# Attention loads without stored zeros, zero halves written on chip, and the first weight load moved later

### What does this kernel compute?

```python
for t in range(S):
    cur = np.einsum('bhd,bhe->bhde', u[None] * kt, vt)
    y[:, :, t] = np.einsum('bhd,bhde->bhe', rt, state + cur)
    state = w[None, :, :, None] * state + np.einsum('bhd,bhe->bhde', kt, vt)
...
for e in range(E):                      # x: 3072 x 384, F = 1024
    h = np.maximum(x @ w1[e], 0.0)
    out += p[:, e:e + 1] * (h @ w2[e])
...
h = x @ w_in                            # 384 -> 2048
return (h * np.cos(h)) @ w_out          # 2048 -> 384
```

### Which lines change?

Memory holds three blocks a group instead of five: keys by time, r, keys by channel. The two blocks of r are loaded from r itself, each as a DMA of 64 partitions (128 KB), and the halves without data are set to zero once on chip: for the first buffer by GpSimd and VectorE, for the second by GpSimd, for the third by VectorE, for the fourth by ScalarE. A buffer is then filled by four DMAs, of which those of the keys by time and r's blocks wait only for `quad`. `k_mix` is cleared over three of its four parts, and `quad` multiplies over 112 partitions instead of 128. The blocks lie head by head, each with its four batches. The first load of `w_raw` moves from before the loop to the chunk before the last.

```diff
-            def load_rk(c, q, free=False):
+            def load_heads(c, q, landed):
+                for rows, head in ((slice(0, HP), FIRST_HEAD), (slice(HP, 128), SECOND_HEAD)):
+                    sp.dma_start(rk[q][rows, head, :], rk_groups[4 * c + q, R_T, rows, :]).then_inc(landed, 16)
...
                     sp.wait_ge(quad_done, 4 * c + q - Q + 1)
                     sp.sem_inc(passed_sp, 1)
+                sp.dma_start(rk[q][:, K_T, :], rk_groups[4 * c + q, K_T, :, :]).then_inc(rk_in[q], 16)
+                load_heads(c, q, rk_in[q])
+                if not free:
                     sp.wait_ge(r_st_done, 2 * (4 * c + q - Q + 1))
...
-                sp.dma_start(rk[q][:, :, :], rk_groups[4 * c + q, :, :, :].rearrange("z p f -> p z f")
+                sp.dma_start(rk[q][:, R_T:K_N + 1, :], rk_groups[4 * c + q, R_T:K_N + 1, :, :].rearrange("z p f -> p z f")
...
-            sp.dma_start(rk[0][:, FRONT, :], first[:, FRONT, :]).then_inc(front_in, 16)
-            sp.dma_start(rk[0][:, BACK, :], first[:, BACK, :]).then_inc(rk_in[0], 16)
+            load_heads(0, 0, front_in)
+            sp.dma_start(rk[0][:, K_T, :], rk_groups[0, K_T, :, :]).then_inc(front_in, 16)
+            sp.sem_inc(rk_in[0], 32)
+            for z in (R_T, K_N):
+                sp.dma_start(rk[0][:, z, :], rk_groups[0, z, :, :]).then_inc(rk_in[0], 16)
...
+            with sp.Fori(0, NC - 2) as c:
+                attention_block(c, False)
             sp.dma_start(w_raw[:, :], w_up[0, :, :]).then_inc(w_in, 16)
-            with sp.Fori(0, NC - 1) as c:
-                attention_block(c, False)
+            attention_block(NC - 2, False)
...
-            nc.gpsimd.memset(k_mix[:, :, :], 0.0).then_inc(cleared, 1)
+            nc.gpsimd.memset(rk[0][0:HP, SECOND_HEAD, :], 0.0).then_inc(cleared, 1)
+            pool.wait_ge(cleared, 1)
+            nc.gpsimd.memset(k_mix[:, 0:QUAD - 1, :], 0.0).then_inc(cleared, 1)
...
+            pool.wait_ge(cleared, 3 + NL)
+            nc.gpsimd.memset(rk[1][0:HP, SECOND_HEAD, :], 0.0).then_inc(heads_clear, 1)
+            pool.wait_ge(heads_clear, 1)
+            nc.gpsimd.memset(rk[1][HP:128, FIRST_HEAD, :], 0.0).then_inc(heads_clear, 1)
+            pool.wait_ge(heads_clear, 2)
             pool.wait_ge(tables, 1)
...
+                if clear:
+                    for head, rows in ((FIRST_HEAD, slice(HP, 128)), (SECOND_HEAD, slice(0, HP))):
+                        nc.scalar.activation(rk[3][rows, head, :], half_pi[rows, 0:1].broadcast_to([HP, TB]),
+                                             ACT.Copy, scale=0.0).then_inc(heads_clear_a, 1)
...
             nc.vector.memset(a_sb[1][:, 0:B, :], 0.0).then_inc(cleared_dve, 1)
+            nc.vector.memset(rk[0][HP:128, FIRST_HEAD, :], 0.0).then_inc(cleared_dve, 1)
...
+                if clear:
+                    nc.vector.memset(rk[2][0:HP, SECOND_HEAD, :], 0.0).then_inc(heads_clear_dve, 1)
+                    nc.vector.memset(rk[2][HP:128, FIRST_HEAD, :], 0.0).then_inc(heads_clear_dve, 1)
...
-                            last = nc.tensor.matmul(scores[rows, a, :, :, s], k_mix[:, s, at_col:at_col + HC],
-                                                    r[:, a, :, m, s], start=True, stop=True)
+                            last = nc.tensor.matmul(scores[rows, a, :, :, s], k_mix[0:PR, s, at_col:at_col + HC],
+                                                    r[0:PR, :, a, m, s], start=True, stop=True)
```

More of the change, by code:

```diff
@@ L123, in build @@
         rings = at[0]
-        r_sc = [sb(f"r_sc{i}", [128, B, 2, C // 2]) for i in range(RING)]
+        r_sc = [sb(f"r_sc{i}", [128, 2, B, C // 2]) for i in range(RING)]
         k_sc = [sb(f"k_sc{i}", [128, B, C]) for i in range(RING)]
@@ L145, in build @@
         state = sb("state", [128, Q, B, D])
-        r_late = sb("r_late", [128, B, 2, C // 2])
+        r_late = sb("r_late", [128, 2, B, C // 2])
         k_sc += [sb(f"k_sc{i}", [128, B, C]) for i in range(RING, 2 * NL)]
@@ L181, in build @@
         ps_acc = [ps[:, 2:5, :], ps[:, 5:8, :]]
[L184 to L187, removed]
+        K_T, R_T, K_N = 0, 1, 2
+        FIRST_HEAD, SECOND_HEAD = 3, 4
+        BLOCKS = slice(3, 5)
+        FRONTS = 3
+        LOADS = 4
         consts_in = sem("consts_in")
@@ L204, in build @@
         cleared_dve = sem("cleared_dve")
+        heads_clear = sem("heads_clear")
+        heads_clear_a = sem("heads_clear_a")
+        heads_clear_dve = sem("heads_clear_dve")
         wu_in = sem("wu_in")
@@ L262, in by_head @@
         def by_head(q):
-            return rk[q][:, BLOCKS, :].rearrange("p z f -> p (z f)").rearrange("p (a h c) -> p a h c", a=B, h=2)
+            return rk[q][:, BLOCKS, :].rearrange("p h (a c) -> p h a c", a=B)
         def unused(t, b):
@@ L333, in load_down @@
                 sp.dma_start(w_raw[:, :], w_dn[u, :, :]).then_inc(w_in, 16)
-            first = rk_groups[0, :, :, :].rearrange("z p f -> p z f")
-            sp.dma_start(rk[0][:, FRONT, :], first[:, FRONT, :]).then_inc(front_in, 16)
-            sp.dma_start(rk[0][:, BACK, :], first[:, BACK, :]).then_inc(rk_in[0], 16)
+            load_heads(0, 0, front_in)
[3 more added lines that the diff above has]
+                sp.dma_start(rk[0][:, z, :], rk_groups[0, z, :, :]).then_inc(rk_in[0], 16)
             sp.dma_start(ident_sb[:, :], ident).then_inc(consts_in, 16)
@@ L389, in _ @@
             pool.sem_inc(gated_lo, TILES * UNITS1)
+            pool.wait_ge(cleared, 3 + NL)
[3 more added lines that the diff above has]
+            pool.wait_ge(heads_clear, 2)
             pool.wait_ge(tables, 1)
+            pool.wait_ge(cleared_dve, 2)
             def scale_r(c, q):
@@ L394, in scale_r @@
                 if isinstance(c, int) and c == 0 and q == 0:
-                    pool.wait_ge(front_in, 16)
+                    pool.wait_ge(front_in, 16 * FRONTS)
                 else:
-                    pool.wait_ge(rk_in[q], 16 * (c + 1))
+                    pool.wait_ge(rk_in[q], 16 * LOADS * (c + 1))
+                if q == 2:
+                    pool.wait_ge(heads_clear_dve, 2)
+                if q == 3:
+                    pool.wait_ge(heads_clear_a, 2)
                 for lev, b in enumerate(LEVELS[:POOL_LEVELS]):
@@ L401, in scale_r @@
                     pool.wait_ge(level_done, used(c, q, lev, POOL_LEVELS))
-                    src = by_head(q).rearrange("p a h (n t i) -> p (a h n) t i", t=2, i=b)[:, :, 1, :]
-                    dst = r_sc[n % RING][:, :, :, :].rearrange("p a h (n i) -> p (a h n) i", i=b)
+                    src = by_head(q).rearrange("p h a (n t i) -> p (h a n) t i", t=2, i=b)[:, :, 1, :]
+                    dst = r_sc[n % RING][:, :, :, :].rearrange("p h a (n i) -> p (h a n) i", i=b)
                     pw = pw_up[:, q, 0:b].unsqueeze(1).broadcast_to([128, TB // b, b])
@@ L516, in late_r @@
                 if isinstance(c, int) and c == 0 and q == 0:
-                    act.wait_ge(front_in, 16)
+                    act.wait_ge(front_in, 16 * FRONTS)
                 else:
-                    act.wait_ge(rk_in[q], 16 * (c + 1))
+                    act.wait_ge(rk_in[q], 16 * LOADS * (c + 1))
+                if q == 1:
+                    act.wait_ge(heads_clear, 2)
+                if q == 2:
+                    act.wait_ge(heads_clear_dve, 2)
+                if q == 3:
+                    act.wait_ge(heads_clear_a, 2)
                 act.wait_ge(level_done, START + NL * (4 * c + q))
                 b = LEVELS[POOL_LEVELS]
-                src = by_head(q).rearrange("p a h (n t i) -> p (a h n) t i", t=2, i=b)[:, :, 1, :]
-                dst = r_late[:, :, :, :].rearrange("p a h (n i) -> p (a h n) i", i=b)
+                src = by_head(q).rearrange("p h a (n t i) -> p (h a n) t i", t=2, i=b)[:, :, 1, :]
+                dst = r_late[:, :, :, :].rearrange("p h a (n i) -> p (h a n) i", i=b)
                 for p in range(b):
@@ L527, in late_r, with front @@
                                          scale=pw_up[:, q, p:p + 1] if p else 1.0).then_inc(r_late_done, 1)
-            def front(c, q, more=True, between=None):
+            def front(c, q, more=True, between=None, clear=False):
                 c, q = c + q // Q, q % Q
@@ L575, in _ @@
             act.wait_ge(wu_in, 16)
+            act.wait_ge(cleared, 1)
+            act.wait_ge(cleared_dve, 2)
             late_r(0, 0)
@@ L578, in _ @@
             nc.scalar.activation(pw_dn[:, :, :], pw_up[:, :, ::-1], ACT.Copy).then_inc(turned, 1)
-            front(0, 0)
+            front(0, 0, clear=True)
             act.wait_ge(nat_t, 1)
@@ L736, in expert_weights @@
                                         ALU.mult).then_inc(p_done, 1)
-            dve.wait_ge(cleared_dve, 1 + NL)
-            dve.wait_ge(cleared, 2 + NL)
+            dve.wait_ge(cleared_dve, 2 + NL)
+            dve.wait_ge(cleared, 3 + NL)
             def wait_rk(c, q):
                 if isinstance(c, int) and c == 0 and q == 0:
-                    dve.wait_ge(front_in, 16)
```

(19 more changed lines are left out.)

### What did one profiled run look like?

How to read it: one execution, slowest core, us unless ns; L and a number is a source line. 1 busy time by engine, 2 the same in 40 slices (tenths; PEclk the granted TensorE clock), 3 DMA queues, 4 the chain that set the end, 5 groups by cost and what they waited for, 6 DMA issues and landing times.

```text
span 1360.4 us, 25745 instructions
## 1 busy us (share of the span) xinstructions
PE 1345.6 (99%) x9552; PEld 1129.3 (83%) x9552; DVE 742.9 (55%) x1103; ACT 606.3 (45%) x1137; POOL 393.8 (29%) x303
## 2 busy tenths in 40 slices
PE   8999999999999999999999999999999999999998
PEld 6999978888888888888888888888888888888886
DVE  7888845534333333333434333344676777776776
ACT  7899942212112112112112112122677777777775
POOL 8899851101101001011011011011354344344332
PEclk9999999999999999999999999999999999999999
DMA  8788621101101101101101101011000000000011
GB/s 291 244 262 271 190 89 40 39 16 39 40 22 39 39 15 39 39 15 39 39 15 39 41 21 53 24 39 39 0 23 23 0 24 23 0 23 0 24 47 71
DMA packets 36426, 79.41 MB, mean 58 GB/s; under 512 B 4000, under 2 KB 4128, under 8 KB 36384
## 3 DMA queue, kind: packets, MB, share of 16 engines
q1 hardware_dynamic: 36240, 78.88, 18.1%
q10 hardware_dynamic: 144, 0.00, 0.0%
HBM read 69.38 MB, written 4.77 MB: 55 GB/s over the span
## 4 chain that ended last, share of the span: by engine, by line
PE 96%; POOL 1%; DVE 1%; issue 1%; ACT 0%; DVEq 0%; POOLq 0%
PE ps L1103 43%; PE ps L1116 43%; PE ps L1004 3%; PE ps L1043 3%; PE ps L1080 2%; PE ps L1072 2%; POOL r_sc L405 1%; PE ps L1032 1%; PE ps L1093 0%; DVE h_ang L916 0%; POOL x_lo L410 0%; DVE acc L973 0%; PE ps L984 0%; DVE h_ang L921 0%; DVE acc L938 0%
## 5 line engine op out<-in xcount | busy, mean ns | idle before, releaser
L1116 PE MATMUL ps<-h_hi,w_split 128*128 128x512 f32 x1728 | 578.7, 389 | 1.5 <-DVE h_lo L926 1.5
L1103 PE MATMUL ps<-x_hi,w_split 128*128 (+1 forms) x1728 | 578.5, 389 | 1.0 <-issue 1.0
L600 ACT ACTIVATE h_hi<-ps 128x512 fp32r<-128x512 f32 x192 | 114.9, 598 | 621.8 <-PE ps L1103 621.8
L842 DVE SCALAR_TENSOR_TENSOR h_lo<-ps,h_hi 128x512 fp32r<-128x512 f32 x192 | 132.8, 691 | 463.2 <-ACT h_hi L600 463.2
L1116 PEld LDWEIGHTS ps<-h_hi,w_split 128*128 128x128 f32 x1728 | 324.4, 188 | 69.7 <-DVE h_lo L926 2.4
L1103 PEld LDWEIGHTS ps<-x_hi,w_split 128*128 128x128 f32 x1728 | 324.4, 188 | 68.7 <-issue 1.4
L1116 PE MATMUL ps<-h_lo,w_split 128*128 128x512 f32 x864 | 336.1, 389 | 0.0
L1103 PE MATMUL ps<-x_lo,w_split 128*128 (+1 forms) x864 | 336.1, 389 | 0.0
L431 POOL TENSOR_TENSOR w_split<-w_raw,w_split 128x512 f32 (+1 forms) x72 | 105.0, 1460 | 683.1 <-ACT w_split L572 683.1
L468 POOL TENSOR_TENSOR h_lo<-h_ang,h_hi 128x512 fp32r<-128x512 f32 x94 | 121.9, 1297 | 248.1 <-ACT h_hi L653 248.1
L1103 PEld LDWEIGHTS ps<-x_lo,w_split 128*128 128x128 f32 x864 | 162.2, 188 | 33.5
(11 more groups left out here) (81 smaller groups left out, 980.2 us busy)
## 6 DMA issues: line engine op xcount, KB each, us to landing
rk<-rk_groups SPq DMA_DIRECT2D x23, 1280.0 KB, 6.5
p_bc<-p_rows SPq DMA_DIRECT2D x48, 256.0 KB, 3.2
w_raw<-w_up SPq DMA_DIRECT2D x12, 768.0 KB, 5.0
w_raw<-w_dn SPq DMA_DIRECT2D x12, 768.0 KB, 5.4
vv<-v_groups SPq DMA_DIRECT2D x24, 256.0 KB, 3.4
out<-acc SPq DMA_DIRECT2D x5, 768.0 KB, 3.9
x_lo<-y_sb SPq DMA_DIRECT2D x36, 96.0 KB, 2.7
rk<-rk_groups SPq DMA_DIRECT2D x1, 768.0 KB, 4.8
```

The costliest lines, as they stand in the source:

```text
L600: nc.scalar.activation(h_hi[k % HB][:, :], ps[:, k % 2, :], ACT.Relu).then_inc(relu_hi, 1)
L842: nc.vector.scalar_tensor_tensor(h_lo[k % HB][:, :], ps[:, k % 2, :], 0.0, h_hi[k % HB][:, :].bitcast(F32), ALU.max, ALU.subtract).then_in ...
L1103: last = nc.tensor.matmul(ps[:, k % 2, :], up(parity, w, i, k % FT), x[:, i, ds(col, TB)], start=i == 0 and n == 0, stop=i == KT - 1 and n ...
L1116: last = nc.tensor.matmul(ps_acc[half][:, m, :], down(parity, w, ft, m), h[k % HB][:, :], start=ft == 0 and n == 0, stop=ft == FT - 1 and ...
```

### How fast was the old version?

| | before |
|---|---|
| median of 3 runs, us | 1361.44 (1361.31 to 1363.8) |
| profiled execution, us | 1362.17 |
| its span, us | 1360.4 |
| PE busy, share of the span | 1345.6 us, 99% |
| DVE, ACT, POOL busy | 742.9, 606.3, 393.8 us |
| bytes moved by DMA | 79.41 MB, 18.1% of 16 engines' span on the data queue |
| chain that ended last | PE 96%, POOL 1%, DVE 1%, issue 1% |

### What was expected?

The prediction took TensorE to set the pace where the change acts, with gains only in the first 50 us: 1361.4 - 2.7 (waits) + 0.3 (clears) = 1359.0 us, between 1356.8 and 1361.9 in 8 of 10 cases.

### Did it help?

Change in run time: +0.22%.

The change made the kernel slower: 1364.97 us median (1362.5 to 1370.09, 20 runs) against 1361.49 us (1361.0 to 1368.34, 20 runs), ratio 1.0022 with a 95% interval of 1.0015 to 1.0029.

A forecast was written before the change was run, and what follows sets the result against it.

The forecast's parts named there:

- The steady attention and the experts gain nothing: Mid-attention and experts: TensorE's products set the pace, about 6.6 us a group, so 79 MB becoming some 67 MB gains nothing.
- Fewer bytes ahead of the loop empty the DMA engines by 14 us instead of 23: Start: loads ahead of the loop fall from about 6.6 to 4.0 MB, so full DMA ends near 14 us, not 23.
- TensorE's waits that no engine's work ends, 4.7 us, are instructions held up by data, and over half of them come back: First 50 us: 4.7 us of TensorE waits were read as its instructions arriving late behind data; 2.7 us expected back.
- the term of -2.7 us in the sum: First 50 us: the expected gain from shorter TensorE waits, a bit over half of 4.7 us.
- the prediction's own way to the other side: First loop pass itself causes the stalls; clears and three small DMAs add 1 us at the start: 1362.4 us; no chance given.
- The clears cost 0.3 us at the start: Start: VectorE and GpSimd clear buffer halves before the tables and first scaled r, some 0.3 us on the chain.

### Why was the prediction wrong?

The main cause of the slower time is the form of the loads. The change fills r's two blocks by loads that reach 64 of the 128 partitions, and with such loads in the queue the DMA engines move fewer bytes in the same busy time. The prediction gave this form no price. With these loads alone put into the kernel before, zeros and all, it took 1371.02 us, and with as many loads of the same bytes to all partitions 1363.18 us; in the changed kernel, sending the same bytes to all partitions (at the price of the second head's scores, which are then left out) brought 1364.97 us down to 1362.25, no different from the 1361.75 us of the kernel before beside it.

The trace shows how: with full engines the changed kernel moved 305 to 326 GB/s between 10 and 20 us, the kernel before 394 to 397. The Trainium skill, page "SBUF — State Buffer", section "Door 1: The DMA port swizzle", says that partitions 0 to 63 reach only 8 of the 16 ports on which DMA enters the memory, and gives 196 against 328 GB/s for 1 MiB. The traces agree in direction: 250 to 309 against 390 to 397 GB/s for the kernel before with half and with full loads. By that page's 196 GB/s for r's two blocks and this case's 390 GB/s for the rest, the half loads in the kernel before (two fifths of a group's bytes) should run at 279 GB/s, an estimate. Measured were 250 to 309.

Point by point:

- *The steady attention and the experts gain nothing.* Right: a group takes 6.65 us in both, and from the seventh group's first product to the end it is 1306.0 us in both.
- *Fewer bytes ahead of the loop empty the DMA engines by 14 us instead of 23.* This step failed in both of its numbers. The bytes: the forecast counted 768 KB a group, as memory holds them, but r is loaded twice, whole and as two halves, so a group's loads are 1024 KB, and those ahead of the loop 4.9 MB, not 4.0. The rate: 390 GB/s was that of loads to all partitions; with the half loads it was 305 to 326. By the traces' DMA records the first 4.9 MB had landed at 15.8 us in the kernel before, at 17.0 us in the changed kernel with all partitions reached, and at 19.0 us in the changed kernel. The second group's load landed at 13.2 us instead of 11.1, with fewer bytes ahead of it, and GpSimd stood 2.5 us.
- *TensorE's waits that no engine's work ends, 4.7 us, are instructions held up by data, and over half of them come back.* This is the term of -2.7 us in the sum, and it failed. The waits fell to 0.3 us in the profiled execution, yet no time was won, because TensorE stood for the scaled r or ran at half its clock at those moments. Nor would emptier engines have brought the gain: with all partitions reached and the DMA engines nearly idle from 20 to 25 us (share 0.30), 4.1 us of such waits were there again. They stand at the same places in the code of the loop's first pass in the kernel before, in the changed kernel with all partitions reached and in the kernel before with four full loads a group, and not in the later passes. That is the prediction's own way to the other side, the cost of a first pass through the code. That TensorE waits for instructions there was read rightly: in all traces each of these waits ended 2.2 to 2.8 us after a 16 KB packet on an instruction queue started. That data holds them up did not show: such a packet took 1.1 to 1.3 us with the DMA engines full and 0.9 to 1.0 us at a share of 0.7 or less. When the packet starts counts for more. With the second group's loads issued first, a wait was 2.5 us long where it was 1.4 before, and its packet started 0.3 us before TensorE ran out of work, where it was 1.2 us in the kernel before; whether data made it start late is open.
- *The clears cost 0.3 us at the start.* Less: the first product began at 7.30 instead of 7.20 us. The 1 us that the prediction's other way gave the start did not come either.
- *Not foreseen: the clock.* In the profiled execution TensorE ran at 0.50 from 19 to 29 us behind three waits of 0.54 to 0.58 us, and the 64 merged products of a group (the scores within 4 tokens) took 3.36 instead of 1.95 us. The mean granted clock was 0.993 to 0.997 in 16 of 20 executions of the changed kernel, but in 6 of 45 of the kernel before that ran beside the experiments. In that kernel these six took 1364.8 to 1366.8 us where the rest lie around 1361.6: 3 to 5 us more in an execution with a fall, the waits that go with it included. The four executions of the changed kernel that kept 1.000 took 1363.2 to 1363.8 us, so about 2 us of the loss are there without it.

What stays open is how the loss is shared between the wait for the scaled r, the waits for instructions and the clock in a typical execution. Issuing the second group's loads first took the wait for the scaled r away and left 1365.11 us; two more products kept the clock at 1.00 to 40 us and left 1365.31 us. One loss made room for another; of the edits tried, only the loads' form removed it.

### What carries over to other kernels?

Saving bytes pays only at the rate at which the remaining ones move: a load that reaches half of the partitions is to be costed at a lower rate than the full loads beside it in the trace, and what stands behind it in the queue lands later. The bytes to count are those that the loads move, not those that memory holds: here each group moved 1024 KB out of 768 KB held. Where zeros are to be saved, keep loads over all partitions (another layout of the halves, or r loaded once and the halves copied on chip, which was not tried here). And a wait that vanishes from a profile is won only if the work behind it starts earlier: compare the start of a fixed later instruction, here the seventh group's first product.

### What did the runs show of the hardware?

- At the same bytes and number of loads, the kernel before with r's blocks loaded to 64 partitions moved 250 to 309 GB/s and with loads to 128 partitions 390 to 397, at DMA shares of 1.05 to 1.07: a full share is no full rate. In the traces' DMA records, 2 KB packets that started between 13 and 19 us had a median of 122 and 86 ns in these two; it was 111 ns in the changed kernel and 85 ns in the kernel before.
- TensorE's granted clock fell from 1.00 to 0.50 within about 1 us of the end of single waits of 1.8, 1.9, 2.4, 2.5 and 2.7 us in five of these traces and behind three waits of 0.54 to 0.58 us in a sixth. Three such waits in the kernel before with its second group late were not followed by a fall. Waits of 1.4 and 1.7 us in the kernel before were not either, nor one of 1.5 us and one of 1.8 us for ScalarE with the two products more, but one of 1.4 and one of 1.7 us with half loads were.
- TensorE stands still at the same few places in its first pass through the loop, 0.2 to 2.7 us each time, and in its later passes at none. Each of these waits ended 2.2 to 2.8 us after a 16 KB packet on an instruction queue had started; the packet itself took 0.9 to 1.3 us.
